# A relayed wait of TensorE in six steps of two MLPs in place of 77

**Profiler page.** How to read it: one execution, slowest core, us unless ns; L and a number is a source line. 1 busy time by engine, 2 the same in 40 slices (tenths; PEclk the granted TensorE clock), 3 DMA queues, 4 the chain that set the end, 5 groups by cost and what they waited for, 6 DMA issues and landing times.

```text
span 1029.7 us, 20537 instructions
## 1 busy us (share of the span) xinstructions
PE 1015.9 (99%) x8430; PEld 1006.2 (98%) x8430; DVE 923.4 (90%) x996; ACT 792.2 (77%) x863; POOL 39.9 (4%) x109
## 2 busy tenths in 40 slices
PE   9999999999999999999999899999999999999998
PEld 9978999999999999999999899999999999999998
DVE  8879989999999999998887599999999999999962
ACT  7878878878788787787778578777777878877763
POOL 0046100000000000000000000000000000000000
PEclk9999999999999999999999999999999999999999
DMA  8830010330321303305146411011011011012000
GB/s 286 281 111 21 1 57 25 120 144 2 144 102 44 143 24 122 144 1 195 42 144 255 165 62 42 1 42 43 1 42 42 2 42 42 1 42 78 21 2 36
DMA packets 20155, 80.19 MB, mean 78 GB/s; under 512 B 2016, under 2 KB 6368, under 8 KB 19040
## 3 DMA queue, kind: packets, MB, share of 16 engines
q1 hardware_dynamic: 20064, 78.91, 21.9%
HBM read 49.81 MB, written 29.10 MB: 77 GB/s over the span
## 4 chain that ended last, share of the span: by engine, by line
PE 87%; DVE 4%; DMA 3%; ACT 3%; issue 3%; SPq 0%; DVEq 0%; ACTq 0%
PE banks L1540 29%; PE banks L1543 29%; PE banks L1544 29%; DMA qk_raw<-qk 1%; DMA form<-v_tiles 1%; DMA w_raw<-w_in 1%; DVE sq_sum L1043 1%; DVE qk_lo L1037 1%; DVE g_lo L1196 0%; ACT qk_hi L555 0%; ACT g_hi L753 0%; ACT work L624 0%; DVE work L1139 0%; DVE g_lo L1144 0%; ACT h1w L607 0%
## 5 line engine op out<-in xcount | busy, mean ns | idle before, releaser
L1540 PE MATMUL banks<-g_hi,w1out 128*128 128x256 f32 (+1 forms) x736 | 206.2, 280 | 0.9 <-DVE g_lo L1144 0.9
L1543 PE MATMUL banks<-g_lo,w1out 128*128 128x256 f32 (+1 forms) x736 | 206.8, 281 | 0.0
L1544 PE MATMUL banks<-g_hi,w1out 128*128 128x256 f32 (+1 forms) x736 | 205.9, 280 | 0.0
L1540 PE MATMUL banks<-xf_hi,h2w 128*128 128x256 f32 (+1 forms) x640 | 178.6, 279 | 4.4 <-ACT banks L653 4.4
L1540 PE MATMUL banks<-xf_hi,h1w 128*128 128x256 f32 (+1 forms) x638 | 179.3, 281 | 2.3 <-DVE h L1155 1.3
L1543 PE MATMUL banks<-g_lo,o2w 128*128 128x256 f32 (+1 forms) x640 | 179.5, 280 | 0.0
L1544 PE MATMUL banks<-g_hi,o2w 128*128 128x256 f32 (+1 forms) x640 | 178.6, 279 | 0.0
L1540 PE MATMUL banks<-g_hi,o2w 128*128 128x256 f32 (+1 forms) x640 | 178.5, 279 | 0.0
L1543 PE MATMUL banks<-xf_lo,h2w 128*128 128x256 f32 (+1 forms) x640 | 178.4, 279 | 0.0
L1544 PE MATMUL banks<-xf_hi,h2w 128*128 128x256 f32 (+1 forms) x640 | 178.3, 279 | 0.0
L1543 PE MATMUL banks<-xf_lo,h1w 128*128 128x256 f32 (+1 forms) x638 | 177.6, 278 | 0.0
(11 more groups left out here) (177 smaller groups left out, 2329.5 us busy)
## 6 DMA issues: line engine op xcount, KB each, us to landing
w_scr<-w_split SPq DMA_DIRECT2D x8, 2048.0 KB, 9.5
qk_raw<-qk SPq DMA_DIRECT2D x23, 512.0 KB, 4.5
h2w<-w_scr SPq DMA_DIRECT2D x4, 1792.0 KB, 7.9
o2w<-w_scr SPq DMA_DIRECT2D x4, 1792.0 KB, 9.2
form<-v_tiles SPq DMA_DIRECT2D x11, 512.0 KB, 4.9
x_scr<-xo SPq DMA_DIRECT2D x11, 512.0 KB, 2.9
form<-x_scr SPq DMA_DIRECT2D x11, 512.0 KB, 4.2
y_tiles<-xo SPq DMA_DIRECT2D x11, 512.0 KB, 5.0
```

The lines of the kernel that those rows point to most:

```text
L1540: nc.tensor.matmul(out, w_hi, m_hi, start=start, stop=False, skip_group_check=True)
L1543: nc.tensor.matmul(out, w_hi, m_lo, start=False, stop=False, skip_group_check=True)
L1544: return nc.tensor.matmul(out, w_lo, m_hi, start=False, stop=stop, skip_group_check=True)
```

**Starting point.**

| | before |
|---|---|
| time, median of 3 runs | 1030.58 us |
| time of the profiled execution | 1031.5 us |
| its span | 1029.7 us |
| TensorE busy (matmuls) | 1015.9 us, 99% of the span, 8430 matmuls |
| VectorE busy | 923.4 us, 90% |
| ScalarE busy | 792.2 us, 77% |
| GpSimd busy | 39.9 us, 4% |
| chain that ended last | TensorE 87%, VectorE 4%, DMA 3%, ScalarE 3% |
| granted TensorE clock, mean | 0.997 of full speed |

**Reference program.**

```python
def _attn_ref(q, k, v, tau):
    qn = q / (np.linalg.norm(q, axis=1, keepdims=True) + 1e-06)
    kn = k / (np.linalg.norm(k, axis=1, keepdims=True) + 1e-06)
    s = kn.transpose(0, 2, 1) @ qn / tau          # 256 x 256
    s = s - s.max(-1, keepdims=True)
    a = np.exp(s)
    a /= a.sum(-1, keepdims=True) + 1e-09
    return (v @ a).astype(np.float32)

def _moe_ref(x, w_in, w_out):
    h = x @ w_in
    g = h * np.cos(h)
    return (g @ w_out).astype(np.float32)

def _moe2_ref(x, w_in, w_out):
    h = x @ w_in
    g = h * (1.0 / (1.0 + np.exp(-h)))
    return (g @ w_out).astype(np.float32)
```

**Change tried.** The list of the steps that have a relayed wait is cut from 38 steps in the first MLP and 39 in the second to three in each; GpSimd's loop and TensorE's waits both go by this list.

```diff
-    RELAYS = [*range(4, M1 - 2), *range(M1 + 4, ALL - 1)]
+    RELAYS = [4, 5, 6, M1 + 4, M1 + 5, M1 + 6]
     RELAY_AT = {q: (n + 1, 1) for n, q in enumerate(RELAYS)}
```

**Outcome.** The edit cost 0.74% of the run time.

The kernel became slower: 1039.19 us, the median of 5 executions, against 1030.58 us, a ratio of 1.0074 with a 95% interval of 1.0048 to 1.0100. The executions of the changed kernel lie far apart, from 1034.90 to 1042.34 us; those of the kernel before lay between 1029.80 and 1031.26 us. The profiled execution of the changed kernel took 1034.9 us, with a span of 1033.1 us, and is the quickest of the five. So the two traces explain 3.4 us; the rest of the loss is taken from the experiments.

What follows compares the result with a forecast made beforehand. TensorE, busy for 99% of the span, was taken to bound the kernel. Dropped relays save 1.9 us in the second MLP and 1.8 in the first, less 0.9 for VectorE, about 2.8 us: 1027.8 us, between 1026.3 and 1036.

Steps and rivals of the forecast that it cites:

- one wait that leaves the slow cadence in the first MLP: Middle of the first MLP: some 20 steps each 0.4 us longer, the time ending at about 1035 us.
- the second MLP at 13 us: Slow cadence in the second MLP as well: 13 us more, on top of about 1035 us.
- 2.8 us net: Both MLPs: 71 dropped relays save 1.9 us and 1.8 us, less about 0.9 us for the wait on VectorE.
- 0.27 to a slower kernel: Whole kernel: chance 0.27 for slower by over 0.2%, against 0.56 for faster and 0.17 for within 0.2%.
- only one of seven tile waits: TensorE's tile waits looked at before the change: one of seven was followed by the slow cadence until the next relay.
- The relay costs about 0.05 us: A second MLP step lasts 9.57 us, its 84 matmuls undisturbed 9.52 us; the first MLP gives the same.
- 1.9 us were forecast: Second MLP: 36 dropped relays worth 1.9 us.
- 0.9 us back in the first MLP for VectorE: First MLP: VectorE is nearly full, so TensorE's wait for it grows and takes back about 0.9 us.
- the danger: TensorE without relays can stay in a second cadence, 0.1178 us a matmul instead of 0.1133, after a short wait.
- a stretch without relays, from 545 to 550 us: Evidence against the slow cadence: 47 matmuls in 5 us there, against 45 from 140 to 145 us.
- its slow example: After 0.22 us at 311.87, 18 matmuls take 2.12 us, 0.1178 us each, until the relay at 314.4.

**Why the prediction was wrong.**

- **The main cause.** A relay is a wait of TensorE, once in a step, for a small GpSimd memset. Without most of the relays, TensorE fell into a slower cadence of matmuls and stayed in it, and that made 1039.19 us of 1030.58. TensorE has two steady cadences here, 113.3 and 117.8 ns from one matmul's start to the next, both at a granted clock of 1.00. A wait can leave the slow one behind. In the kernel before, the relay of the next step ended it: in all eight traces together (the kernel before, the changed one and six variants) 14 relays met the slow cadence, and the fast one followed each of them. Without relays the slow cadence lasted, and no wait of TensorE is seen in those stretches. With the second MLP's relays cut to three, as in the change, and the first MLP held at the fast cadence for most of its steps in four ways (all of its relays kept; one a tile behind its wait on VectorE; one a tile ahead of that wait; that wait taken away by giving VectorE less to do), four traces of four show the second MLP slow from the first step without a relay on: 3,094 matmuls x 4.44 ns = 13.7 us. Putting these relays back in the second of the four took the time from 1040.26 to 1028.89 us, which is the kernel before (ratio 0.9996, 0.9978 to 1.0015). In the changed kernel's own profiled execution, at 1034.9 us the quickest of five, it was the first MLP instead, slow from 351 to 578 us, 8.5 us. That its slower executions, up to 1042.34 us, lost the time in the second MLP is concluded from those variants; they were not traced themselves. The sizes fit: with the second MLP slow in place of the first, 1034.9 - 8.5 + 13.7 = 1040.1 us, an estimate, and three of the four took 1038.40, 1039.19 and 1040.41 us.

- **The step that failed: the chance of the slow cadence, and the second MLP left out of the range.** The prediction had the mechanism. It priced one wait that leaves the slow cadence in the first MLP at about 8 us (8.5 measured) and the second MLP at 13 us (13.7 measured). But its sum took the 71 dropped relays as a gain, 2.8 us net, and it gave 0.27 to a slower kernel since "only one of seven tile waits" in the kernel before was followed by the slow cadence. That is the chance for one wait, and it was about right: in the eight traces together 8 of 50 such waits in the first MLP were. A state that nothing ends must be counted over all the waits of the stretch. With one in seven, and each wait taken as independent, eight waits miss it together only with (6/7)^8 = 0.29, so its own count made slower the likelier side. For the second MLP it named no wait that could leave the slow cadence, and its range ended at 1036 us, without the 13 us. That is where the runs showed the larger loss.

- **The saving, in size near enough.** "The relay costs about 0.05 us" was right. In the second MLP 1.9 us were forecast and 1.2 us measured. The step that was left out: the relay's pause, just ahead of a hidden product that waits for ScalarE, also kept TensorE from coming there too early. Without it TensorE reaches that product 0.20 us behind its input from ScalarE instead of 0.25 us, and in the last step of each tile 0.10 us instead of 0.20, where a wait of 0.07 us then gives back a third of the gain. The forecast took 0.9 us back in the first MLP for VectorE, and no such loss showed: a fast tile takes 41.0 us instead of 41.2, nearly all of its four relays' worth.

- **The evidence against the danger didn't bear.** The prediction pointed to a stretch without relays, from 545 to 550 us, that was fast. No wait stands in that stretch, and without waits TensorE needs no relay: with VectorE relieved of most of the sums of its input forms in the first MLP, so that TensorE doesn't wait there, 3,486 matmuls keep the fast cadence with no relay. The danger was the waits that removing the relays makes. In the steps with relays, the second MLP of the kernel before has none to be seen; the relays hid one in every tile. The prediction also called the 0.22 us at its slow example a wait; that is the distance between two starts, 0.11 us of which is the matmul's own.

- **The clock gate is not it.** The granted clock is 1.00 (the level of 2.4 GHz) in both cadences, which differ by 4%. At the level of 1.2 GHz (granted clock 0.50) the changed kernel's matmuls start 0.21 us apart, behind the 3.1 us stall between the MLPs, from 581.3 to 584.6 us, and nowhere in its steady steps. By the Trainium skill, "TensorE: Matmul & The Clock Gate", section "What's actually happening", TensorE's gate passes half the pulses or all; the trace agrees. The same page, section "Wait — 56ns, not 53.3ns?", gives N / 2.4 GHz + 2.5 ns from start to start, an estimate of 109.2 ns for 256 columns. The measured 113.3 and 117.8 ns, each with a weight load of its own, are both above that, and the page has no second value at that clock; the measurement decides.

**What to carry to other kernels.**

When one engine is busy for 99%, read the distance between the starts of its instructions, step by step, and not the share: 325 and 337 matmuls in 38 us look alike in its busy share. A pause that looks like pure cost can carry two jobs at once, to hide a tight wait and to end a bad state, so look at the margin of the wait next to it before it goes. And a chance that recurs, of a state that nothing ends, has to be counted over all the times it can occur.

**What the runs showed of the hardware.**

TensorE, at a granted clock of 1.00 and with no wait, runs the same stream of 256-column matmuls and weight loads at 113.3 or at 117.8 ns for hundreds of microseconds: 3,486 matmuls in a row at the one, 3,094 at the other. A matmul's record tells them apart too, with 276 ns in the changed kernel's fast stretches and 281 ns in its slow one.

Waits of the same length and place, 0.18 us from start to start, were followed by either cadence: in the second MLP 11 of 12 such waits by the fast one (nine in the changed kernel, two of three with one relay there). A slighter wait, 0.15 us behind the end of its input in the first step there without a relay, was followed by the slow one in four traces of the five in which the second MLP has three relays. The last regular step of the second MLP, which never had a relay, has the same margin in the kernel before and in the variant with the second MLP's relays put back; the fast cadence followed it in the one, the slow one in the other.

In the fast cadence a relay draws one distance between starts from 113 to 142 ns, and about 0.05 us in all with the few matmuls around it. All 14 relays that met the slow cadence, in eight traces, ended it. It is no safe place to be, though: of 210 relays that met the fast cadence two were followed by the slow one, at 137.4 us in the kernel before and at 135.1 us in the variant with one relay a tile ahead of the first MLP's wait. Why a wait leaves one or the other was not settled.

TensorE's weight loads were busy for 98% in the kernel before and after, so they tell the cadences apart no better than its matmuls. The Trainium skill, "Perfetto Trace Analysis", section "Identifying the Most-Contended Engine", says that matmul busy time is not a good measure of how near TensorE is to its peak, and advises the rate of its arithmetic and the weight loads' busy share instead. The 99% here agrees with the first half; the weight loads' share did not help in this case.
